# Second MLP of an attention-plus-two-MLPs kernel: all products of a step in one run, then the output matmuls of the step before

## What was changed

TensorE no longer alternates. In step k + 1 it runs all seven products, 42 matmuls, one after the other, and then all four gates' output matmuls of step k, 36 in a row. The one exception is the first gate of step 0, which stays ahead of the products of step 1. ScalarE and VectorE are reordered to it: the copies and adds that hand the product banks over come first, and the gates' splits (`upper_gate`, `lower_gate`) of a step move behind them, two of step 0 into step 1. GpSimd makes the low part of the input weights before that of the output weights. SyncE issues the load of the input weights one step ahead of that of the output weights. The rows of the first token half are copied out in the order 3, 4, 5, 0, 1, 2, and the special order of gates in step 7 is gone.

```diff
--- before.py
+++ after.py
@@ -65,7 +65,7 @@
     B11, B21, B22, T1, T2, T3, T4 = range(7)
     PRODUCTS = ((A11, B11, 0), (A12, B21, 1), (S2, T2, 0), (S1, T1, 1), (S3, T3, 0), (S4, B22, 1), (A22, T4, 0))
     BLOCKS = ((0, 0), (1, 1), (0, 1), (1, 0))
-    COPIED = ((0, 1, 2, 3, 4, 5), (3, 4, 5, 0, 1, 2))
+    COPIED = (3, 4, 5, 0, 1, 2)
     KEPT = 2
     PIECES = 4
 
@@ -339,13 +339,9 @@
 
             return 4 * k + 1 + (0, 1, 3, 2)[q]
 
-        def block_order(k):
-
-            return (0, 1, 3, 2) if k == FPAIRS - 1 else (0, 1, 2, 3)
-
         def block_used(k, q):
 
-            return 4 * k + 1 + block_order(k).index(q)
+            return 4 * k + q + 1
 
         def row_complete(engine, g, t):
 
@@ -353,11 +349,11 @@
             if i == GROUP - 1:
                 engine.wait_ge(weighed, block_used(FPAIRS * (g + 1) - 1, (3, 2)[half]))
             else:
-                engine.wait_ge(row_full, (GROUP - 1) * (2 * g + COPIED[g].index(t) // GROUP) + i + 1)
+                engine.wait_ge(row_full, (GROUP - 1) * (2 * g + COPIED.index(t) // GROUP) + i + 1)
 
         def row_out(g, t):
 
-            return GROUP * g + [r for r in COPIED[g] if r % 2 == t % 2].index(t) + 1
+            return GROUP * g + [r for r in COPIED if r % 2 == t % 2].index(t) + 1
 
         def quadrant(g, c, half):
 
@@ -466,7 +462,7 @@
             for f in range(EARLY_SLOTS, FT):
                 load_weights(0, f)
 
-            def load_pair(k):
+            def load_in(k):
 
                 f = 2 * (k % FPAIRS)
                 if k == 0:
@@ -476,6 +472,10 @@
                 for a in range(2):
                     sp.dma_start(in_raw[:, 2 * a:2 * a + 2, :, :].rearrange("p e c m -> p (e c) m"),
                                  w_in_dram[1][:, :, P * (f + a):P * (f + a + 1)]).then_inc(in_arrived, 16)
+
+            def load_out(k):
+
+                f = 2 * (k % FPAIRS)
                 after(sp, out_made, 2 * k)
                 sp.dma_start(out_raw[:, :, :], w_out_dram[1][:, f:f + 2, :]).then_inc(out_arrived, 16)
 
@@ -484,16 +484,21 @@
                 sp.wait_ge(row_copied[t % 2], row_out(g, t))
                 sp.dma_start(out_dram[g, t, rows, :], y_out[t][rows, :]).then_inc(stored[t], 16)
 
-            for k in range(FPAIRS + 3):
-                load_pair(k)
-            for t in COPIED[0]:
-                store(0, t)
-            for k in range(FPAIRS + 3, STEPS):
-                load_pair(k)
-            for t in COPIED[1]:
-                store(1, t, slice(0, D if t == COPIED[1][-1] else P))
+            for k in range(2):
+                load_in(k)
+                load_out(k)
+            load_in(2)
+            for k in range(2, STEPS):
+                if k + 1 < STEPS:
+                    load_in(k + 1)
+                load_out(k)
+                if k == FPAIRS + 1:
+                    for t in COPIED:
+                        store(0, t)
+            for t in COPIED:
+                store(1, t, slice(0, D if t == COPIED[-1] else P))
             for t in range(TILES):
-                sp.wait_ge(stored[t], 16 * (2 + (t == COPIED[1][-1])))
+                sp.wait_ge(stored[t], 16 * (2 + (t == COPIED[-1])))
 
 
         @block.gpsimd
@@ -626,9 +631,8 @@
             for k in range(1, STEPS):
                 if k + 1 < STEPS:
                     in_operands(k + 1)
+                    lower_in(k + 1)
                 lower_out(k)
-                if k + 1 < STEPS:
-                    lower_in(k + 1)
 
 
         @block.scalar
@@ -812,28 +816,31 @@
 
                 if k >= 1:
                     copy_bank(k, u_sum[0], 0, 1, 0)
+                    copy_bank(k, u_sum[1], 0, 3, 2)
                 relu(k, 0, u_sum[0])
-                if k >= 1:
-                    upper_out(k)
-                    copy_bank(k, u_sum[1], 0, 3, 2)
-                else:
+                if k == 0:
                     upper_gate(k, 0)
                     keep_y(CHUNKS - 1, tuple(range(KEPT, KT)))
                 copy_bank(k, v_sum, 1, 4, 1)
-                if k >= 1:
-                    upper_gate(k, 0)
                 if 1 <= k < STEPS - 1:
                     upper_in(k + 1)
+                if k == 1:
+                    upper_gate(k - 1, 2)
+                    upper_gate(k - 1, 3)
                 relu(k, 1, v_sum)
-                if k == FPAIRS:
-                    copy_row(0, 1)
                 relu(k, 3, h_ps[0][:, 0:HALF])
                 relu(k, 2, u_sum[1])
+                if k == 0:
+                    upper_gate(k, 1)
+                    return
+                upper_gate(k, 0)
+                upper_out(k)
                 upper_gate(k, 1)
+                upper_gate(k, 2)
                 if k == FPAIRS:
                     copy_row(0, 3)
                     copy_row(0, 5)
-                upper_gate(k, 2)
+                    copy_row(0, 1)
                 upper_gate(k, 3)
 
 
@@ -873,7 +880,7 @@
                 gates(k)
             for t in (3, 5, 1):
                 copy_row(1, t)
-            t = COPIED[1][-1]
+            t = COPIED[-1]
             act.wait_ge(row_copied[t % 2], row_out(1, t))
             act.dma_start(out_dram[BATCH - 1, t, D:P, :], y_out[t][D:P, :]).then_inc(stored[t], 16)
 
@@ -1114,26 +1121,33 @@
                 if k == 0:
                     keep_y(0)
                 relu6_product(k, 0, u_sum[0])
-                lower_gate(k, 0)
                 if k == 0:
+                    lower_gate(k, 0)
                     keep_y(1)
                 add_bank(k, v_sum, 0, 5, 3)
+                if k == 1:
+                    lower_gate(k - 1, 2)
+                    lower_gate(k - 1, 3)
                 relu6_product(k, 1, v_sum)
                 add_bank(k, u_sum[1], 1, 6, 2)
-                if k == FPAIRS:
-                    copy_row(0, 0)
-                    copy_row(0, 2)
                 relu6_product(k, 3, h_ps[0][:, 0:HALF])
+                relu6_product(k, 2, u_sum[1])
+                if k == 0:
+                    lower_gate(k, 1)
+                    return
+                if k < FPAIRS - 1:
+                    second_operand(k - 1)
+                lower_gate(k, 0)
+                if k == FPAIRS - 2:
+                    second_operand(k)
                 lower_gate(k, 1)
-                relu6_product(k, 2, u_sum[1])
+                lower_gate(k, 2)
                 if k == FPAIRS:
                     copy_row(0, 4)
-                lower_gate(k, 2)
+                    copy_row(0, 0)
                 lower_gate(k, 3)
-                if 1 <= k < FPAIRS - 1:
-                    second_operand(k - 1)
-                if k == FPAIRS - 2:
-                    second_operand(k)
+                if k == FPAIRS:
+                    copy_row(0, 2)
 
             dve.wait_ge(act_setup, 1)
             invert(NTILE - 1, NTILE - 1)
@@ -1404,31 +1418,20 @@
                     elif s == FPAIRS - 1 and q >= 2:
                         last.then_inc(row_full, 1)
 
-            def step(k):
-
-                order = block_order(k)
-                weigh_gate(k, order[0])
-                multiply(k + 1, 0)
-                multiply(k + 1, 1)
-                weigh_gate(k, order[1])
-                multiply(k + 1, 2)
-                multiply(k + 1, 3)
-                weigh_gate(k, order[2])
-                multiply(k + 1, 4)
-                multiply(k + 1, 5)
-                weigh_gate(k, order[3], (0,))
-                multiply(k + 1, 6)
-                weigh_gate(k, order[3], (1, 2))
-
             with pe.Fori(0, CHUNKS - 1) as c:
                 chunk(c)
             chunk(CHUNKS - 1, last=True)
             for p in range(3, 7):
                 multiply(0, p)
-            for k in range(STEPS - 1):
-                step(k)
-            for q in block_order(STEPS - 1):
-                weigh_gate(STEPS - 1, q)
+            for k in range(STEPS):
+                if k == 0:
+                    weigh_gate(k, 0)
+                if k + 1 < STEPS:
+                    for p in range(7):
+                        multiply(k + 1, p)
+                for q in range(4):
+                    if k or q:
+                        weigh_gate(k, q)
 
 
 _INS = ["q", "k", "v", "proj", "moe_w_in", "moe_w_out", "moe_a", "moe_b", "moe2_w_in", "moe2_w_out"]
```

## The computation

```python
def _moe2_ref(x, w_in, w_out) -> np.ndarray:
    h = x @ w_in
    relu6 = np.clip(h + 3.0, 0.0, 6.0)
    g = h * relu6 / 6.0
    return (g @ w_out).astype(np.float32)
```

## Baseline

| | |
|---|---|
| median of 3 runs | 746.42 us |
| profiled execution | 747.15 us |
| its span in the trace | 745.3 us |
| TensorE matmul busy | 737.5 us (99%) |
| TensorE weight load busy | 592.2 us (79%) |
| VectorE busy | 532.6 us (71%) |
| ScalarE busy | 489.8 us (66%) |
| GpSimd busy | 336.1 us (45%) |
| TensorE in the chain that ended last | 96% |
| granted TensorE clock, whole span | 1.00 of full speed |

### Its profile

One profiled execution on the slowest core, in us unless ns is written; L12 is line 12 of the kernel. 1 busy time (PEld: TensorE's weight loads), 2 busy tenths in 40 slices (PEclk: granted clock), 3 DMA queues, 4 the chain that ended last, 5 costly groups with the idle time before them and its releaser, 6 DMA issues.

```text
span 745.3 us, 11394 instructions
## 1 busy us (share of the span) xinstructions
PE 737.5 (99%) x3820; PEld 592.2 (79%) x3820; DVE 532.6 (71%) x979; ACT 489.8 (66%) x869; POOL 336.1 (45%) x322
## 2 busy tenths in 40 slices
PE   9999999999999999999999999999999999999997
PEld 4766676666676888888888888899898988989896
DVE  6988777877767888888888888875566554444433
ACT  5877777778666888677667766855545556554552
POOL 3544464554431544000000526545777677675650
PEclk9999999999999999999999999999999999999999
DMA  7564535533300233000000010101121211512102
GB/s 192 122 159 121 140 95 141 139 80 89 97 1 29 85 111 87 1 0 0 0 0 0 1 57 1 57 28 57 58 83 59 85 58 57 169 58 86 57 28 85
DMA packets 45506, 51.71 MB, mean 69 GB/s; under 512 B 4416, under 2 KB 31760, under 8 KB 45456
## 3 DMA queue, kind: packets, MB, share of 16 engines
q1 hardware_dynamic: 45136, 50.54, 24.2%
q10 hardware_dynamic: 320, 0.53, 0.3%
HBM read 35.00 MB, written 3.15 MB: 51 GB/s over the span
## 4 chain that ended last, share of the span: by engine, by line
PE 96%; DVE 3%; issue 0%; ACT 0%; DVEq 0%
PE y_ps L1329 18%; PE h_ps L1378 16%; PE y_ps L1400 12%; PE o_ps L1243 9%; PE t_ps L1225 8%; PE r_ps L1400 6%; PE h_ps L1259 6%; PE h_ps L1260 6%; PE h_ps L1261 6%; PE s_ps L1215 4%; PE s_ps L1211 4%; DVE probs L939 2%; PE p_ps L1187 1%; PE o_ps L1280 1%; PE p_ps L1243 1%; DVE x_lo L960 1%
## 5 line engine op out<-in xcount | busy, mean ns | idle before, releaser
L539 POOL TENSOR_SCALAR probs<-probs,row_inv 128x768 f32<-128x768 f32 x96 | 94.3, 985 | 107.7 <-DVE row_inv L944 107.7
L1329 PE MATMUL y_ps<-g_hi,slot 128*128 128x512 f32 x384 | 126.0, 389 | 0.0
L939 DVE TENSOR_SCALAR_CACHE_REDUCE probs<-s_ps 128x768 f32<-128x768 f32 x96 | 91.7, 956 | 21.5 <-PE t_ps L1225 18.7
L653 ACT ACTIVATE probs<-probs,least 128x768 f32<-128x768 f32 x96 | 89.5, 933 | 4.8 <-DVE probs L939 4.0
L1225 PEld LDWEIGHTS t_ps<-ident,probs 128*128 128x128 f32 x576 | 63.2, 141 | 32.6 <-issue 23.3
L608 POOL TENSOR_TENSOR in_lo<-in_raw,in_hi 128x448 fp32r<-128x448 f32 x64 | 76.2, 1221 | 28.1 <-ACT in_hi L769 28.1
L1329 PEld LDWEIGHTS y_ps<-g_hi,slot 128*128 128x128 f32 x384 | 72.1, 188 | 15.0
L1225 PE MATMUL t_ps<-ident,probs 128*128 128x128 f32 x576 | 82.3, 278 | 0.9 <-DVE pt_first L954 0.9
L1072 DVE SCALAR_TENSOR_TENSOR gate_lo<-t_gate,gate_hi 128x384 fp32r<-128x384 f32 x64 | 37.7, 610 | 54.3 <-ACT gate_hi L802 54.2
L1378 PE MATMUL h_ps<-xb_hi,in_lo 128*128 128x384 f32 x224 | 75.6, 338 | 0.0
L1378 PE MATMUL h_ps<-xb_hi,in_hi 128*128 128x384 f32 x224 | 75.5, 337 | 0.0
(11 more groups left out here) (128 smaller groups left out, 1735.7 us busy)
## 6 DMA issues: line engine op xcount, KB each, us to landing
in_raw<-in_moe_w_in SPq DMA_DIRECT2D x32, 256.0 KB, 2.9
out_raw<-in_moe_w_out SPq DMA_DIRECT2D x16, 512.0 KB, 3.5
w_raw<-in_moe_w_in SPq DMA_DIRECT2D x16, 256.0 KB, 2.7
w_raw<-in_moe_w_out SPq DMA_DIRECT2D x16, 256.0 KB, 2.8
raw<-in_q SPq DMA_DIRECT2D x16, 192.0 KB, 3.2
v_nat<-in_v SPq DMA_DIRECT2D x16, 192.0 KB, 3.3
raw<-in_k SPq DMA_DIRECT2D x15, 192.0 KB, 3.4
k_main<-q_main SPq DMA_DIRECT2D x15, 192.0 KB, 2.6
```

The source lines that it names most:

```text
L539: nc.gpsimd.tensor_scalar(probs[j % 4][:, :], probs[j % 4][:, :], row_inv[:, r:r + 1], 1.0, ALU.mult, ALU.mult).then_inc(normed, 1)
L939: nc.vector.tensor_scalar(probs[r][:, :], s_ps[j % 2][:, 0:SEQ], MASKED, None, ALU.min, ALU.min, accum_out=least[:, r:r + 1]).then_inc(cla ...
L1329: last = mm(y_ps[d][:, :], still, moving, start=(f == 0 and a == 0), stop=(f == FT - 1 and a == 2))
```

## On the chip

Slower: a run takes 1.8% more time than it did.

The changed kernel takes 760.06 us (median of 6 runs, 758.33 to 761.02), the kernel before 746.38 us beside it: a ratio of 1.0178, 95% interval 1.0167 to 1.0189. It is 13.7 us slower where 2.2 us less was forecast. Four of the six executions, the profiled one among them, took 759.9 to 761.0 us at a mean granted TensorE clock of 0.993, the other two 758.3 and 758.6 us at 0.998 and 0.997.

What follows compares the result with a forecast made beforehand. TensorE, busy for 99% of the span, was taken to set the end. Shorter distances between product and output matmuls were to save 0.15 us a step, 2.2 us over 15 steps, giving 744.2 us, range 742.4 to 747.0.

Steps and rivals of the forecast that it cites:

- gates, operand splits and loads get more room than before: In the second MLP's steps: the new order gives this work more time than before; no cost was put on it.
- VectorE's add at its duration of before: At the product banks' handovers: an add was taken at 0.55 us, as in the profile before the change.
- The gain of long rows: TensorE in the second MLP: less alternating between products and outputs saves 0.15 us a step, 2.2 us over 15 steps.
- The handovers of the product banks: Five a step, each with one product (1.05 us) to hide in, an estimated 0.1 to 0.3 us left each.
- the 0.1 us that was put down for a miss: Wait at each of five handovers a step if they miss: 0.1 us each, 7.5 us in 15 steps.
- The slower outcome at 754 us: Second MLP: the kernel ends slower, at about 754 us, if the handovers miss; chance of slower by over 0.2% 0.15.

Runs made afterwards that it cites:

- the kernel with operand work from step 2 on: The changed kernel with step 0's last gate splits early in step 1 and operand work only in steps 2 to 7, mostly in the product phase: 744.91 us.

## Afterwards

### Why the prediction was wrong

**What happened.** The change made the kernel 13.7 us slower because VectorE came late, in the steps up to 7, for the one add that frees the bank for a step's fourth product. TensorE waited 10.7 us for it, in steps 2, 4, 5 and 7, the longest time 4.9 us. Behind the waits it ran slower: the 24 product matmuls left in the step, 4.17 us at full pace, took 7.19 us in step 2, 6.04 in step 5, and about 4.4 in steps 4 and 7, some 5.4 us more in all. Against that stand 15 steps that are 0.17 us shorter each, 2.6 us. 10.7 + 5.4 - 2.6 = 13.5 us. From the first output matmul of step 0 to the end the changed kernel takes 758.1 - 497.2 = 260.9 us and the kernel before 745.3 - 497.8 = 247.5, so 13.4 us more.

**The step that failed** was the sentence that gates, operand splits and loads get more room than before, by which their waits stood in the sum at nothing. It holds for the time between a value and its reader on TensorE. It didn't follow VectorE's own program, in which the operand of the second token half stands ahead of four low gate parts and those ahead of the add. In the new order the work between the last product of a step and that add in the next is one chain. From step 3 to step 4 it ran from 545.3 to 556.6 us, with 5.3 us of operand work in it. In steps 8 to 15, without operand work, nothing waits. With the operand work left out (the second token half then multiplies the first half's operand), the kernel took 745.44 us; with the same work moved into VectorE's pauses between the products, 746.38 us; with it put back behind the gates, 765.54 us.

**What tipped it over** wasn't in the prediction at all, which took VectorE's add at its duration of before and didn't price its other operations. The order of the other engines decides what runs side by side. After the change GpSimd's low parts and sums fall together with VectorE's low gate parts, and these went from 652 to 1137 ns each, the low part of the operand from 1168 to 1867 ns. With GpSimd's low parts cut to 64 columns (the rest of those tiles keeps old values) and VectorE's program untouched, they fell to 612 and 958 ns, and all waits from step 3 on vanished (749.67 us; 745.63 us with step 1 mended as well). So place and collision are both needed for the loss of steps 4 to 7: removing either one removes it. The collision alone costs TensorE nothing: in the fastest kernel below the low gate parts still take 1222 ns each (mean between 530 and 625 us). Step 2 is the exception. Its wait of 4.9 us, the longest, has a third part, the tight start: step 0's last two gate splits were moved into step 1, whose output run is only 27 matmuls long. Moving them to an earlier pause took 1.1 us off that wait (757.73 us). Leaving out all operand work, with the splits still late, left 1.6 us of it. With the splits early, no operand work in step 1 and the rest of it in VectorE's pauses, it was gone.

**What was right.** The gain of long rows: 0.15 us a step was forecast, and a step takes 15.51 us where it took 15.68: 0.06 us less for the products, of which 42 take 7.30 us, and 0.12 less for the outputs. One more alternation of shapes in a step cost 0.07 us a step and 0.8 us in all. The handovers of the product banks, which were named as the way to a slower kernel, hold with one product to hide in: the 42 product matmuls run in 7.30 us in each of the last eight steps. The one that failed, the add for the fourth product, was late by the work queued ahead of it, by up to 4.9 us, and not by the 0.1 us that was put down for a miss. The slower outcome at 754 us had the right side and the wrong reason.

**What the change is worth when mended.** With step 0's last splits early in step 1, operand work from step 2 on and spread over VectorE's pauses, the kernel takes 744.37 us (744.10 to 744.65), ratio 0.9963 (0.9950 to 0.9977) to the kernel before. The forecast was 744.2 us, so the size of the gain was right for an order of VectorE that the change didn't have.

### What to carry to other kernels

When the order of a saturated engine is changed, walk the program of every helper engine from its last input in a step to its first deadline in the next, and add up all that is queued between, rare extra work included. Put extra work of a strictly ordered engine where it waits anyhow, not in front of a chain with a deadline. Don't carry a VectorE duration over to a new schedule without asking what GpSimd does at that moment.

### What the runs showed of the hardware

- VectorE and GpSimd slowed each other where all of VectorE's operands were in SBUF. Alone, a low gate part (two SBUF inputs, 128x384) takes 0.56 us and one of GpSimd's sums of 128x256 0.74 us. Side by side, four of the first went in 4.12 us, and the sums took 0.93 us each. An add with one input in PSUM stayed at 0.55 us in all kernels. The Trainium skill, SBUF — State Buffer, section "SBUF: two separate sides", says that a VectorE operation with two SBUF inputs contends with GpSimd operations that read SBUF, for a shared pair of ports, and that one in a performance mode with two ports contends too. The rows agree for the operations with two SBUF inputs. A cast with one SBUF input was hit as well (128x768: 1290 ns on average, 556 with GpSimd's low parts cut narrow); whether it ran in such a mode no row shows. The same section of the Trainium skill calls the pair an exclusive lock held for the whole instruction. A pair of operations took about 4.12 / 4 = 1.03 us here, less than 0.56 + 0.74 = 1.30, so not all of the two durations is exclusive.
- TensorE's granted clock fell behind some of the waits, and their length alone doesn't say behind which. Behind 4.93 us of idling in step 2 it was 0.59 over the next 7.1 us, near the 1.2 GHz level for most of them, with 0.32 us from one 384-column matmul to the next instead of 0.173. Behind 1.76 us in step 5 it was 0.72 over 6.0 us. Behind 1.75 us in step 4 and 2.25 us in step 7 it stayed at 1.00. What decides this stays open.
- A restart cost something at full clock too. Behind a wait of 0.5 us (in the kernel with operand work from step 2 on) the clock stayed at 1.00, and the 24 matmuls took 4.46 us instead of 4.17; behind the 2.25 us in step 7 of the changed kernel they took 4.43.
- Outputs of 128x512 directly behind products of 128x384 start 0.231 us apart, later in the run 0.227 us, and the first product behind an output block takes 1.07 us where the next takes 1.04. The cause of these differences wasn't looked into.
